# Matmuls of zeros on TensorE during the first block's attention of a fused attention and two-MLP kernel

## The diff under test

VectorE sets the first 256 columns of `x_raw` to zero at its start (this buffer is first written by the kernel proper after block 0's attention). TensorE waits for that, and then multiplies these zeros by themselves, as 128x128 by 128x256 float32 matmuls, into parts of PSUM that nothing has in use: four before the first scores, three after the scores of pair 0, three after those of pair 2, four before the transposes of pair 1, and four before those of pair 2. Their results are never read.

```diff
+        zeros_ready = sem("zeros_ready")
...
+            def idle_work(n, bank):
+
+                for _ in range(n):
+                    nc.tensor.matmul(bank[:, 0:2 * P], x_raw[:, 0, 0:P], x_raw[:, 0, 0:2 * P], start=True, stop=True)
+
+
+            pe.wait_ge(zeros_ready, 1)
+            idle_work(4, first_ps[NPAIR - 1][:, 1, :])
             for pair in range(NPAIR):
                 scores(pair, first_ps[pair])
+                idle_work([3, 0, 3, 0][pair], first_ps[NPAIR - 1][:, 1, :])
             pe.wait_ge(ident_in_sem, 16)
             transposes(0, first_ps[0])
             outputs(0, first_ps[0][:, 0, :])
             for pair in range(1, NPAIR):
+                if pair < NPAIR - 1:
+                    idle_work(4, first_ps[0][:, 1, :])
                 transposes(pair, first_ps[pair])
                 first_tile(0, pair - 1)
...
+            nc.vector.memset(x_raw[:, 0, 0:2 * P], 0.0).then_inc(zeros_ready, 1)
             dve.wait_ge(mask_in_sem[1], 16)
             for pair in range(2):
                 take_scores(pair, first_ps[pair])
```

## The computation

```python
# _attn_ref: q, k, v are (4, 8, 768, 64); mem_k, mem_v are (4, 8, 8, 64)
for c in range(S // 32):                      # chunks of 32 queries
    l_start, r_end = max(0, c * 32 - 16), min(S, c * 32 + 32 + 8)
    k_full = np.concatenate([mem_k, k[:, :, l_start:r_end]], axis=2)
    v_full = np.concatenate([mem_v, v[:, :, l_start:r_end]], axis=2)
    scores = scale * np.matmul(q_c, k_full.transpose(0, 1, 3, 2))
    a = np.exp(scores - np.max(scores, axis=-1, keepdims=True))
    a = a / (np.sum(a, axis=-1, keepdims=True) + 1e-09)
    out[:, :, c * 32:c * 32 + 32] = np.matmul(a, v_full)
# x: (3072, 512)
h = x @ w_in;  r = np.maximum(h, 0.0);  x = (s * (r * r) + b) @ w_out       # d_ff 2048
g = x @ w_gate;  out = (g / (1 + np.exp(-g)) * (x @ w_val)) @ w_out2        # d_ff 1536
```

## Where the time went without the edit

| what | value |
|---|---|
| time, median of 3 (lowest to highest) | 1227.18 us (1226.72 to 1227.31) |
| the profiled execution, its own time | 1226.77 us |
| its span in the profile | 1225.0 us |
| PE busy | 1202.2 us, 98% of the span |
| DVE / ACT / POOL busy | 436.7 / 407.6 / 61.4 us |
| PE's share of the chain that ended last | 96% |

### Profiler output for the unedited kernel

How to read it: one execution, slowest core, us unless ns; L and a number is a source line. 1 busy time by engine, 2 the same in 40 slices (tenths; PEclk the granted TensorE clock), 3 DMA queues, 4 the chain that set the end, 5 groups by cost and what they waited for, 6 DMA issues and landing times.

```text
span 1225.0 us, 15738 instructions
## 1 busy us (share of the span) xinstructions
PE 1202.2 (98%) x6624; PEld 984.7 (80%) x6624; DVE 436.7 (36%) x652; ACT 407.6 (33%) x666; POOL 61.4 (5%) x44
## 2 busy tenths in 40 slices
PE   5899999999999999999999999999999999999998
PEld 4688888888888888888888888888888888888887
DVE  5445443353344343334443223232223223222222
ACT  3555443443353353355552121122112112112111
POOL 5455000000000000000000000000000000000000
PEclk9999999999999999999999999999999999999999
DMA  7343111121121111212231010001001001000000
GB/s 238 98 136 117 69 36 48 35 91 35 35 82 56 36 70 48 61 69 96 94 118 46 1 69 1 1 5 65 1 1 69 1 1 69 1 1 35 1 1 35
DMA packets 24980, 63.33 MB, mean 52 GB/s; under 512 B 2768, under 2 KB 3152, under 8 KB 23376
## 3 DMA queue, kind: packets, MB, share of 16 engines
q1 hardware_dynamic: 21408, 50.80, 13.1%
q10 hardware_dynamic: 3504, 11.54, 2.4%
HBM read 49.74 MB, written 12.58 MB: 51 GB/s over the span
## 4 chain that ended last, share of the span: by engine, by line
PE 96%; ACT 1%; POOL 1%; DVE 1%; DMA 1%; issue 0%; SPq 0%; DVEq 0%; ACTq 0%
PE ps L370 18%; PE ps L372 18%; PE ps L371 18%; PE ps L395 8%; PE ps L396 7%; PE ps L397 7%; PE ps L431 5%; PE ps L432 5%; PE ps L430 5%; PE ps L363 2%; PE ps L351 2%; PE ps L338 2%; DMA first_k<-k_t 0%; POOL w_lo L298 0%; ACT pt_sb L494 0%; POOL y_sb L311 0%
## 5 line engine op out<-in xcount | busy, mean ns | idle before, releaser
L370 PE MATMUL ps<-x_hi,w_hi 128*128 128x512 f32 x888 | 349.5, 394 | 1.7 <-DVE x_lo L659 1.7
L372 PE MATMUL ps<-x_hi,w_lo 128*128 128x512 f32 x888 | 346.8, 391 | 0.0
L371 PE MATMUL ps<-x_lo,w_hi 128*128 128x512 f32 x888 | 346.5, 390 | 0.0
L370 PEld LDWEIGHTS ps<-x_hi,w_hi 128*128 128x128 f32 x888 | 167.1, 188 | 36.7 <-issue 2.0
L372 PEld LDWEIGHTS ps<-x_hi,w_lo 128*128 128x128 f32 x888 | 167.2, 188 | 35.5
L371 PEld LDWEIGHTS ps<-x_lo,w_hi 128*128 128x128 f32 x888 | 167.2, 188 | 34.0
L395 PE MATMUL ps<-hid_hi,w_hi 128*128 128x512 f32 x384 | 153.7, 400 | 1.8 <-DVE hid_lo L683 1.8
L396 PE MATMUL ps<-hid_lo,w_hi 128*128 128x512 f32 x384 | 150.1, 391 | 0.0
L397 PE MATMUL ps<-hid_hi,w_lo 128*128 128x512 f32 x384 | 149.7, 390 | 0.0
L720 DVE TENSOR_TENSOR hid<-ps,act_a 128x512 f32<-128x512 f32 x72 | 49.8, 692 | 264.0 <-ACT act_a L576 263.9
L576 ACT ACTIVATE act_a<-ps 128x512 f32<-128x512 f32 x72 | 43.0, 597 | 242.6 <-PE ps L372 242.6
(11 more groups left out here) (75 smaller groups left out, 1025.1 us busy)
## 6 DMA issues: line engine op xcount, KB each, us to landing
stage<-w SPq DMA_DIRECT2D x68, 256.0 KB, 2.7
k_sb<-k_t SPq DMA_DIRECT2D x20, 384.0 KB, 3.3
v_sb<-v_t SPq DMA_DIRECT2D x20, 384.0 KB, 3.5
x_scratch<-y_sb ACTq DMA_DIRECT2D x6, 1024.0 KB, 3.8
x_raw<-x_scratch SPq DMA_DIRECT2D x6, 1024.0 KB, 4.8
q_sb<-q_t SPq DMA_DIRECT2D x20, 256.0 KB, 2.7
out<-y_sb ACTq DMA_DIRECT2D x5, 1024.0 KB, 4.4
first_k<-k_t SPq DMA_DIRECT2D x4, 384.0 KB, 5.6
```

What stands on the lines that cost most here:

```text
L370: nc.tensor.matmul(bank, hi, x_hi[:, k, :], start=(k == 0), stop=False)
L371: nc.tensor.matmul(bank, hi, x_lo[:, k, :], start=False, stop=False)
L372: return nc.tensor.matmul(bank, lo, x_hi[:, k, :], start=False, stop=(k == DK - 1))
```

## Expected

PE runs without a gap from about 60 us, so only block 0's attention chain before can change the end. Gains of 2.0 + 1.0 + 0.8 = 3.8 us, less 0.4, gave 1223.8 us, between 1221.4 and 1226.7.

## Timing with the edit

Run time stayed within half a per cent, down by 0.30%.

The changed kernel takes 1223.7 us (median of 11; 1221.73 to 1226.14), the kernel before 1227.18 (median of 11; 1225.05 to 1230.32). The ratio is 0.9970, 95% interval 0.9959 to 0.9981: 3.5 us faster, and the interval stands for 2.3 to 5.0 us. The profiled execution has a span of 1219.8 us (own time 1222.67), against 1225.0 (1226.77): 5.2 us by span, 4.1 by time. PE busy is 1203.3 us, 1.1 more than before, zeros included.

A forecast was written before the change was run, and what follows sets the result against it.

The forecast's parts named there:

- by 15 to 24 us in place of 35: Block 0's attention: PE's clock was expected at its higher level by 15 to 24 us instead of about 35.
- PE nearly without gaps from 10 us on: Block 0's attention: with the zeros filling its waits, PE was expected to be nearly without gaps from about 10 us.
- pair 2: transposes, products, outputs: Block 0's chain at pair 2: 0.86 us from transposes, 0.83 from outputs, about 0.3 from products between; 2.0 us gained.
- pairs 0 and 1: Block 0's earlier transposes: 0.86 us each if the clock rises before 15 and 21 us; 1.0 counted for both.
- the fall of the clock at 40 to 45 us: Clock at 0.69 over 40 to 45 us costs 1.55 us; denser work before may spare it, half counted, 0.8.
- what later waits swallow: Waits on weight pieces after the gains were expected to swallow a part, 0.4 us.
- The feared slower case of 1230 us: Zeros cost twice the estimate, delay transposes 1.9 us at two places, later clock fall stays or grows; slower: chance 0.04.

## Review

### Why the prediction was right

**The cause.** The kernel became faster because PE's clock is at its higher level during block 0's attention, on whose chain PE's own work lies. Before, eight transposes took 1.94 us for pairs 1 and 2; after, 1.08. With all matmuls of zeros kept but cut to 32 columns of weights and 2 of data, so that four of them occupied PE for 0.59 us and not 3.57, the kernel took 1227.04 us, a ratio of 1.0003 (0.9992 to 1.0015) to the kernel before, whose median beside it was 1226.73: nothing else in the change gains more than 1.0 us. By the Trainium skill, "TensorE: Matmul & The Clock Gate", section "What's actually happening", the lower speed is the default and activity releases it; the traces agree, with the first scores at 1.56 us without zeros and 0.89 behind 3.57 us of them, though with only those first zeros kept they took 1.56 again, behind 3.78 us, and the second scores 0.89.

**When the clock rises.** The prediction said by 15 to 24 us in place of 35. It rose sooner, by 4.7 us in the profiled execution. The prediction also had PE nearly without gaps from 10 us on; waits of 1.10, 0.97 and 0.40 us remained, and the level stayed up. But that first rise isn't what pays: with only the four zeros before the first scores left the kernel took 1226.84 us (ratio 0.9998, 0.9988 to 1.0009). In its trace the clock was down again at 15.24 us, where the transposes of pair 0 took 1.94, and those of pairs 1 and 2 started when they did in the kernel before. It was up from 29.36 us on, which gave a lead of 3.3 us at 42.17, and that was lost to a wait of 4.13 us behind a late weight piece and to another fall of the clock. With all groups but the first the kernel took 1224.18 us (ratio 0.9978, 0.9965 to 0.9992). The groups in the later waits, which hold the level up, carry the gain.

**The terms.** Read from the leads in the two profiled executions, that is, by how much sooner the same work starts in the changed kernel:

| term | predicted, us | traces, us |
|---|---|---|
| pair 2: transposes, products, outputs | 2.0 | 1.8 (2.41 to 4.21) |
| pairs 0 and 1 | 1.0 | 2.4 (0 to 2.41) |
| the fall of the clock at 40 to 45 us | 0.8 | 1.5 (4.21 to 5.71) |
| what later waits swallow | -0.4 | -0.5 (5.71 to 5.20) |
| sum | 3.4 | 5.2 by span |

The mechanism of each was right, and two were set too small. The term for pairs 0 and 1 was cut from 1.7 to 1.0 for doubt about the rise, and it left out that the scores of pair 1 end 0.7 us sooner (9.76 to 9.03), which moves the softmax behind them, and that those of pair 3 end at 14.43 in place of 14.94, so that nothing else stands before the transposes. For pair 2 the products between gave 0.1 us and not 0.3, since its outputs then waited 0.40 us for the copy. The fall at 40 to 45 us was counted half and is wholly gone in the profiled execution.

**Why the time still fits.** The medians differ by 3.5 us, the two profiled executions by 4.1 in time and 5.2 in span. The changed kernel's executions don't all do as well as the profiled one: those with a mean granted clock of 0.999 had spans of 1219.5 to 1221.3 us, the four at 0.996 or 0.997 spans of 1221.6 to 1224.2. No trace of such an execution was kept, so it isn't shown which term is smaller there. Besides, the time of the changed kernel exceeds its span by 1.92 to 2.93 us (2.4 at the median), that of the kernel before by 1.75 to 1.84 wherever both are known. So some 0.6 us that the span gains isn't in the time, and the gain by span is about 4.1 us at the median, an estimate from 3.5 and 0.6. What these 0.6 us are isn't shown; the zeros alone don't make them, as with all groups but the first the excess was 1.79 to 1.86. That the forecast of 1223.8 lay so near to 1223.7 is thus partly luck: terms that were too small by 1.8 us in the profiled execution met executions that gain less and time outside the span.

**The cost of a matmul of zeros.** Estimated at 0.48 us at the lower level, from transposes; it is 0.89 (3.57 for four) there and 0.50 at the higher. The estimate fits one instruction, 0.45 us for 256 columns; but such a matmul appears as two instructions in the trace, where a transpose is one. The feared slower case of 1230 us rested on that doubling, and the doubling came true without harm: at the lower level the zeros ran only before the first scores, where PE had 4.5 us to wait for the load, and in the waits of 2 us before the transposes of pairs 1 and 2 the clock was up, four took 1.99, and 0.96 us of idle time was left. Where they did run at the lower level ahead of work that was ready, in the kernel without the first group, three took 2.87 us and held the scores of pair 1 up from 8.14 to 8.85. The first group thus makes the others cheap; whether that shows in the time is open, as the ratios with and without it (0.9970 and 0.9978) overlap.

**What was given back.** The lead was 5.7 us behind the scores of pair 4 and 3.1 at its transposes. VectorE's steps between took 10.1 us in place of 7.4, as the earlier work now ran beside more of GpSimd's weight splits (6.8 us of them in place of 3.7): the normalisation took 2.04 us in place of 0.95. With GpSimd's subtractions turned into memsets in both kernels the same steps took 7.2 us in both. 2.1 us of it came back at once, since a wait of 2.03 us before the next outputs (at 59.14 us in the kernel before), for a copy that stood behind the cast of a late weight piece, didn't occur any more. The clock also fell again, from 45.7 us, behind a wait of 2.94 (0.66 over 45 to 50 us). Filling that wait with five more zeros removed the fall but gained nothing that is shown (ratio 0.9967 against 0.9970), as the next transposes waited for VectorE until 50.7 us anyway.

### What to carry to other kernels

Where TensorE waits often in a stretch whose chain contains its own work, look at the durations of one kind of work in that stretch and in a dense one: a ratio near two (here 1.94 to 1.08 us) is the clock, and matmuls of zeros in waits that are longer than they are can buy it back, here 3.5 us of 1227. They have to be in the waits ahead of the work that counts: a warm-up alone was lost by the next waits. A lead won early isn't yet a gain, as the late weight piece showed that took 3.3 us back. A fall of the clock behind which another engine ends later costs nothing, so check what the next work waits for before filling further.

### What the runs showed of the hardware

- A float32 matmul of 128x128 by 128x256 appears as two instructions and takes 0.89 us at the lower level; a float32r product of 512 columns takes 0.43. That is four times as much for a column (3.5 against 0.84 ns). By the Trainium skill, "FP8 and Floating Point Precision", section "TensorE Precision Notes", true float32 makes four passes; the trace agrees. A float32 transpose was not a measure of it: it is one instruction, 0.24 us for 128 columns.
- VectorE's operations with two inputs in SBUF took up to 2.1 and 2.6 times as long beside GpSimd's subtractions (2.04 us in place of 0.95 for 128x768, 1.75 in place of 0.68 for 128x512) and had their plain durations beside its memsets. By the Trainium skill, "SBUF — State Buffer", section "Who interferes with whom", such an operation contends with a GpSimd instruction that reads SBUF and not with one that only writes it; both traces agree. One with a single tensor as input was slowed too: the step of `hid` with a column, 128x512, took 1.27 us beside a subtraction, 0.92 beside a memset and 0.50 where it ran mostly alone.
- The granted clock in the profile's windows reads 1.00 before the first rise though matmuls run at 1.2 GHz; only later falls show (windows of 5 us read 0.69 in the kernel before, 0.66 in the changed one, and 0.54 and 0.52 with the first zeros alone).
